# Earlier copies of the first weight's high halves, and four products of zeros at the start

### What does this kernel compute?

```python
scores = q @ k.T / sqrt(64)                      # per batch and head
gamma = 1 - 2.0 ** (-5 - arange(8))              # per head
x = (scores * where(i >= j, gamma ** (i - j), 0)) @ v      # -> x [2304, 512]

h = x @ w_in                                     # [512, 1024], the "first weight"
solu = h * softmax(h)
y = layernorm(solu) * g_ln @ w_out               # [1024, 512]

a = y @ w_in2                                    # [512, 2048]
g = where(a >= 1, a, where(a <= -1, 0, (a + 1) ** 2 / 4))
out = g @ w_out2                                 # [2048, 512]
```

### What was edited?

The one list of steps becomes two. ScalarE makes the high parts at steps (1, 4), (2, 0), (2, 1), (2, 2) in place of (2, 0), (2, 2), (3, 0), (3, 2); GpSimd makes the low parts at (2, 2), (2, 3), (3, 0), (3, 2). At the start VectorE fills one more tile with zeros, first of its memsets, and TensorE multiplies it four times (512 columns, plain f32) into a PSUM bank that is not yet in use, before it waits for anything else. The second half of the query decay is issued ahead of the tables in ScalarE's DMA queue, and no longer behind them.

```diff
+WARM = 4
+        zeros = at("zeros", col_xs, [BANK])
-        WIN_AT = ((2, 0), (2, 2), (3, 0), (3, 2))
+        WIN_HI_AT, WIN_LO_AT = ((1, 4), (2, 0), (2, 1), (2, 2)), ((2, 2), (2, 3), (3, 0), (3, 2))
 # gpsimd
                     decayed(b, t)
-                    if (b, t) in WIN_AT:
-                        lo_win(WIN_AT.index((b, t)))
+                    if (b, t) in WIN_LO_AT:
+                        lo_win(WIN_LO_AT.index((b, t)))
 # scalar
             act.dma_start(qdec[:, 0:half], q_decay[:, 0:half]).then_inc(first_dec, 16)
+            act.dma_start(qdec[:, half:2 * half], q_decay[:, half:2 * half]).then_inc(qdec_in, 16)
             act.dma_start(tables[:], const_tables).then_inc(tables_in, 16)
-            act.dma_start(qdec[:, half:2 * half], q_decay[:, half:2 * half]).then_inc(qdec_in, 16)
...
-            act.wait_ge(zeroed, 4)
+            act.wait_ge(zeroed, 5)
...
-                    if (b, t) in WIN_AT:
-                        hi_win(WIN_AT.index((b, t)))
+                    if (b, t) in WIN_HI_AT:
+                        hi_win(WIN_HI_AT.index((b, t)))
 # vector
+            dve.memset(zeros[:], 0.0).then_inc(zeroed, 1)
             dve.memset(ps_update, 0.0).then_inc(zeroed, 1)
 # tensor
-            pe.wait_ge(zeroed, 4)
+            pe.wait_ge(zeroed, 1)
+            for _ in range(WARM):
+                pe.matmul(ps_out0[1][:, 0, 0:BANK], zeros[:, 0:P], zeros[:], start=True, stop=True)
+            pe.wait_ge(zeroed, 5)
```

### What did one profiled run look like?

One profiled execution on the slowest core, in us unless ns is written; L12 is line 12 of the kernel. 1 busy time (PEld: TensorE's weight loads), 2 busy tenths in 40 slices (PEclk: granted clock), 3 DMA queues, 4 the chain that ended last, 5 costly groups with the idle time before them and its releaser, 6 DMA issues.

```text
span 709.9 us, 9952 instructions
## 1 busy us (share of the span) xinstructions
PE 675.9 (95%) x4032; PEld 566.2 (80%) x4032; DVE 309.4 (44%) x496; ACT 217.6 (31%) x394; POOL 134.4 (19%) x115
## 2 busy tenths in 40 slices
PE   5967499999999999999999999999999999999998
PEld 4755478888888888898888888888888888888897
DVE  5623257606417146128743444335333453343443
ACT  2322245515315235232222422224222242222322
POOL 3333413322403312819900000000000000000000
PEclk9978789999999999999999999999999999999999
DMA  8994012000000001014100100001000010000100
GB/s 333 404 406 157 1 61 90 1 0 1 1 0 1 1 0 60 1 53 155 60 1 0 60 0 0 0 0 59 0 0 0 0 59 0 0 0 0 59 1 30
DMA packets 21633, 36.54 MB, mean 51 GB/s; under 512 B 1761, under 2 KB 10977, under 8 KB 21601
## 3 DMA queue, kind: packets, MB, share of 16 engines
q1 hardware_dynamic: 21168, 35.73, 13.7%
q10 hardware_dynamic: 432, 0.36, 0.2%
HBM read 31.36 MB, written 4.72 MB: 51 GB/s over the span
## 4 chain that ended last, share of the span: by engine, by line
PE 90%; ACT 3%; POOL 2%; DVE 2%; DMA 1%; issue 1%; SPq 0%; ACTq 0%; POOLq 0%
PE psum L887 28%; PE psum L874 27%; PE psum L826 14%; PE psum L795 11%; PE psum L733 3%; PE psum L769 3%; PE psum L747 2%; PE psum L808 1%; PE psum L763 1%; POOL win L375 1%; DMA qk<-qk 1%; ACT lnT L497 1%; POOL qk L371 1%; DVE solu L644 1%; ACT junk L486 1%
## 5 line engine op out<-in xcount | busy, mean ns | idle before, releaser
L874 PE MATMUL psum<-ys,w 128*128 128x512 f32 (+1 forms) x960 | 208.4, 368 | 0.0
L887 PE MATMUL psum<-w,gs 128*128 128x512 f32 x864 | 207.8, 390 | 0.1
L874 PEld LDWEIGHTS psum<-ys,w 128*128 128x128 f32 x960 | 169.0, 188 | 31.0
L887 PEld LDWEIGHTS psum<-w,gs 128*128 128x128 f32 x864 | 161.3, 188 | 33.5 <-DVE gs L688 0.7
L684 DVE SCALAR_TENSOR_TENSOR gate<-ramp 128x512 f32<-128x512 f32 (+1 forms) x80 | 57.4, 718 | 166.7 <-ACT ramp L531 166.7
L795 PE MATMUL psum<-win,xs 128*128 128x512 f32 x432 | 103.1, 393 | 0.0
L795 PEld LDWEIGHTS psum<-win,xs 128*128 128x128 f32 x432 | 79.9, 188 | 16.0
L826 PE MATMUL psum<-lnT,wout 128*128 128x512 f32 x384 | 88.7, 391 | 0.7 <-DVE lnT L652 0.7
L531 ACT ACTIVATE ramp<-psum 128x512 f32<-128x512 f32 (+1 forms) x80 | 44.3, 554 | 144.8 <-PE psum L874 144.8
L539 ACT ACTIVATE gs<-gate 128x512 fp32r<-128x512 f32 (+1 forms) x80 | 47.1, 589 | 125.5 <-DVE gate L686 125.5
L826 PEld LDWEIGHTS psum<-lnT,wout 128*128 128x128 f32 x384 | 71.6, 188 | 17.0 <-issue 2.3
(11 more groups left out here) (59 smaller groups left out, 432.5 us busy)
## 6 DMA issues: line engine op xcount, KB each, us to landing
kv<-kv SPq DMA_DIRECT2D x16, 512.0 KB, 13.9
qk<-qk SPq DMA_DIRECT2D x15, 512.0 KB, 13.6
out<-stage SPq DMA_DIRECT2D x18, 256.0 KB, 2.0
w_raw<-w_in SPq DMA_DIRECT2D x16, 256.0 KB, 2.8
w_raw<-w_out SPq DMA_DIRECT2D x16, 256.0 KB, 3.0
win_raw<-w_in SPq DMA_DIRECT2D x4, 512.0 KB, 15.9
wout_raw<-w_out SPq DMA_DIRECT2D x4, 512.0 KB, 14.0
qk_tail<-qk SPq DMA_DIRECT2D x4, 256.0 KB, 14.0
```

What stands on the lines that cost most here:

```text
L874: last = pe.matmul(ps_a[f % 4][:, 0:wide], w[:, a, k * P:(k + 1) * P], ys[:, x, k, 0:wide], start=(k == 0 and (a, x) == (0, 0)), stop=(k = ...
L887: last = pe.matmul(ps_o[t][:], gs[:, c % GS, x, t * P:(t + 1) * P], w[:, a, :], start=(c == 0 and (x, a) == (0, 0)), stop=(c == K2 - 1 and ...
```

### What were the times without the change?

| | us |
|---|---|
| median of 3 executions (lowest, highest) | 712.33 (711.15, 713.17) |
| the profiled execution, its own time | 712.13 |
| the profiled execution, its span | 709.9 |
| TensorE busy | 675.9 (95%) |
| VectorE busy | 309.4 (44%) |
| ScalarE busy | 217.6 (31%) |
| GpSimd busy | 134.4 (19%) |

### Faster or slower?

Change in run time: -3.2%.

| | before, us | after, us |
|---|---|---|
| median (lowest, highest) | 712.17 (711.15, 713.17), 4 executions | 689.21 (688.66, 690.18), 4 executions |
| the profiled execution, its own time | 712.13 | 688.66 |
| its span | 709.9 | 686.8 |
| first product of the stage behind retention | 98.03 | 75.34 |

The ratio is 0.9679, with a 95% interval from 0.9661 to 0.9697: 23.0 us less. The spans differ by 23.1 us and the stage starts by 22.7 us, so almost all of it comes from retention. The forecast was 684.4 us, with a range up to 687.5; 4.8 us of the gain are missing.

A forecast was written before the change was run, and what follows sets the result against it. TensorE was taken to set the pace, interrupted by waits on GpSimd. From 712.3 us, 27.6 us for retention and 0.3 us for the start were subtracted, giving 684.4 us, range 682.0 to 687.5.

The forecast's parts named there:

- the four stops of TensorE in batches 2 and 3: Retention, batches 2 and 3: TensorE's four waits for GpSimd's decayed queries, 20.7 us, leave the path with ScalarE's earlier copies.
- the pace of the undisturbed batch 1: Retention: batch 1's scores began at 22.83 us, batch 2's at 38.36, so each undisturbed batch takes 15.5 us.
- the queries' loads are by then about a tile ahead: Retention, batches 2 and 3: query loads arrive about a tile early, so GpSimd can run ahead of TensorE.
- end at 38.36 + 31.1 + 1.0 = 70.4 us: Retention's end: batch 2's start, two undisturbed batches and the last tile's output; 27.6 us less than 98.03.
- The start: Kernel start: zero products may raise the clock early, but the second tile's queries land only before 9.62 us; 0.3 us gain.
- The feared loss: Kernel start: up to 2 us lost if four cold zero products of 512 columns push the first scores back.
- The other way out: Batches 2 and 3: subtractions in two tiles running still delay queries 20.7 us, zeros cost 2 us; about 715 us; slower 0.01.
- The forecast's reason: Batches 2 and 3: GpSimd needs 1.28 us per tile's queries, TensorE over 3 us per tile, so 2.34 us more fits.

### Why was the prediction right in its mechanism and 5 us short?

**The direction and the main cause were right.** The forecast said that the four stops of TensorE in batches 2 and 3 would go because ScalarE's copies of the first weight are made before GpSimd reaches its subtractions. They went: TensorE's waits for decayed queries there fell from 20.7 us to none, and the kernel from 712.17 to 689.21 us. That this is the cause is shown from both sides. With the early copies, the start as in the change and the subtractions at their old steps, the kernel took 687.55 us beside a before of 712.47; with the later subtractions in place of the early copies it took 704.06; with both lists moved and nothing done at the start, 690.56 beside a before of 711.39.

**What a stop cost was counted rightly.** The 23 us are not only idle time. The score products behind a stop took 2.08 us where they take 1.09, and with the other products behind the four stops this sums to 8.8 us in the chain of before (2.7, 2.5, 1.6 and 1.9, each against the same groups at the full clock). Stops and slow products together are 29.5 us. The forecast did not add these up; it took the pace of the undisturbed batch 1, 15.5 us, for the two batches, and that leaves out both. Its 27.6 us are 1.9 us fewer, in part because this pace holds a pause of 1.02 us, which is thereby counted twice.

**The step that failed is "the queries' loads are by then about a tile ahead", and with it the sum "end at 38.36 + 31.1 + 1.0 = 70.4 us".** It looked at the queries and not at the last load of retention in the queue, and put the wait for it at nothing. The values of the tails of batches 2 and 3 share one buffer with those of batches 0 and 1, and are loaded behind every tile of batch 3; batch 1, whose pace the sum took, has no such load. With the queue full, at 406 GB/s from 40 to 50 us, that load landed 14.1 us after its issue, at 56.63 us. Before, VectorE asked for it at 64.55 us and found it there; in the kernel after it was ready for the values at 50.7 us, 13.9 us earlier, and the load became the wait that ends last. TensorE stood 3.54 us, and its clock fell (granted 0.50 from 58.75 to 60.83 us): the groups behind the stop took 1.56 us more than at the full clock. That is 5.1 us, and the next stage began at 75.34 us where 70.4 were forecast, or 70.1 with the gain at the start.

Two runs show that the cause is this load. With a second buffer and the load taken early the wait vanished, the next stage began at 71.16 us, and the kernel took 684.74 us: 26.7 us less than the kernel before beside it, where the forecast, which has no such wait, said 27.9. With the load put another 2 MB later in the queue it landed 5.6 us later and the kernel took 694.14 us. So the wait is shown to be this load's; removing it gave back 4.2 us of the stage's start and not 5.1. All these kernels, that before too, show pauses of TensorE for which the profile names no releaser: 1.27 us at 53.5 us in the change, 1.55 us with the second buffer. The kernel with the second buffer has six in batches 2 and 3, 3.6 us together, where the pace of batch 1 allows for two of 1.02 us; the 1.6 us more are about what its stage start lacks to the forecast's 32.1 us from the start of batch 2 (33.8 us, from 37.36 to 71.16). What causes the pauses stays open.

**The start was right in sign and a little small.** The forecast gave it 0.3 us, since the second tile's queries land at 9.6 us whatever TensorE does. The start alone measured 0.7 us (ratio 0.9985, interval 0.9975 to 0.9996). What the trace shows is that the products from 8.18 us on keep the pace of the full clock, and that batch 2 began at 37.75 us in place of 38.36. The feared loss did not come: the zeros took 6.62 us and pushed the first scores back by 2.6 us, but the load's landing covers that. How much of the 0.7 us belongs to the zeros and how much to the queue order was not measured apart.

**The other way out**, that the subtractions in two tiles running still hold up the queries by 20.7 us, did not happen: GpSimd was busy without a break from 50 to 60 us, and no product waited for it. The forecast's reason was loose: 1.28 us for a tile's queries and 2.34 us for a subtraction are 3.6 us, more than the 3.3 us that a full tile takes TensorE, so GpSimd's lead must have taken up the rest.

### What carries over to other kernels?

When a stall is taken away, list everything that TensorE will now ask for earlier, each with the time at which it is ready in the old trace and the time at which it is first used there. The one with the least slack is the new limit: here 7.7 us of slack against 13.9 us by which the request moved. A load that is issued last into a full queue, because its buffer is shared with an earlier user, is the first suspect.

Two other ways around this wait were not run: VectorE's mask of the tail put ahead of the decay of the tail values, which by the order of the program would free the scores of the next tile but not the update behind them, and the load issued from another engine's queue.

Work that passes through two engines in turn is safest with the first part made well ahead: early copies gave the whole gain (687.55 us), late subtractions in their place a third (704.06 us).

### What did the runs show of the hardware that was not expected?

VectorE and GpSimd slow each other. The timelines of VectorE and GpSimd in the kernel after:

```profile
46.71 2.13 DVE L589 TENSOR_TENSOR kv<-kv,tables 128x512 f32<-128x512 f32 x1
...
56.66 1.61 DVE L589 TENSOR_TENSOR v_tail<-v_tail,tables 128x512 f32<-128x512 f32 x1 [5.98 <-DMA v_tail<-v_tails]
```

```profile
45.95 2.35 POOL L377 TENSOR_TENSOR win<-win_raw,win 128x1024 fp32r<-128x1024 f32 x1
...
55.38 2.34 POOL L377 TENSOR_TENSOR win<-win_raw,win 128x1024 fp32r<-128x1024 f32 x1
57.68 1.71 POOL L373 TENSOR_TENSOR qk<-qk,qdec 128x512 f32<-128x512 f32 x1
```

VectorE's decay of a tile takes 0.68 us alone. Started within one of GpSimd's subtractions it ended 0.54 us after the subtraction did, both times (48.84 against 48.30, 58.27 against 57.72). That fits an operation that stands until the subtraction is over better than one that runs slower throughout. GpSimd's operation behind it lost time too: the query decay that began at 57.68 us, before VectorE was done, took 1.71 us in place of 1.28. The Trainium skill, page "SBUF — State Buffer", section "SBUF: two separate sides", says that a VectorE operation with two SBUF inputs and a GpSimd operation that reads SBUF hold a shared pair of ports exclusively, and that the later one blocks; the rows agree. So the change put a subtraction just where VectorE was on the path, which cost 0.9 us: from landing to mask it took 1.57 us here, and 0.63 us in the run with the later load, where no subtraction was under way.

TensorE's clock reacts to short stops. Behind 1.76 us of idle time at 43.22 us in the kernel with early copies alone, sixteen score products took 2.08 us at a granted clock of 0.50, the lower level (1.2 GHz); a pause of 0.96 us had come shortly before, at 39.4 us. Behind 1.22 us at 58.90 us in the same kernel they took 1.16 us at a granted clock of 1.00, the higher level (2.4 GHz), and with the second buffer they took 1.09 us shortly behind a pause of 1.55 us. The Trainium skill, page "TensorE: Matmul & The Clock Gate", section "The HAM clock gate (the "warmup" mystery)", names the same two levels and says that the ramp varies from run to run. The start agrees: without the zeros the products were slow until 12.6 us in one kernel (the one before) and until about 16 us in another with the same start (the two lists moved, nothing else). The row of the granted clock does not show this slow pace: it reads 1.0 there.
